# One sorted order of the rows by a single scan, 18 static gathers into a sorted buffer, and eight expert blocks unrolled

**Profile.** The page is one execution under the profiler, slowest core; times in us unless marked ns, Lnnn a source line. Parts: engine busy times, 40 slices in busy tenths (PEclk is TensorE's granted clock), DMA queues, the critical chain, the costliest instruction groups (busy, mean ns, idle before and its releaser), DMA issues.

```text
span 910.2 us, 16469 instructions
## 1 busy us (share of the span) xinstructions
PE 841.6 (92%) x4940; PEld 761.6 (84%) x4940; DVE 602.5 (66%) x1174; ACT 486.1 (53%) x929; POOL 111.1 (12%) x186
## 2 busy tenths in 40 slices
PE   5999999649999999999968999999999999999993
PEld 3878786348999999999967998988999997989992
DVE  6888895564455545454437777778777778777762
ACT  3557763214445544545326666666666666666651
POOL 3122111111100110110750000002000002000002
PEclk9999999857999999999969999999999999999998
DMA  6498883025535444544413212223211223221001
GB/s 134 98 217 183 196 183 82 1 78 195 171 122 164 155 160 140 170 156 129 125 31 134 70 48 70 70 70 106 81 57 59 69 70 108 78 66 49 23 1 69
DMA packets 116306, 95.34 MB, mean 105 GB/s; under 512 B 66760, under 2 KB 95464, under 8 KB 116256
## 3 DMA queue, kind: packets, MB, share of 16 engines
q1 hardware_dynamic: 109920, 78.81, 30.6%
q0 software_dynamic: 6336, 16.01, 5.6%
HBM read 85.32 MB, written 9.47 MB: 104 GB/s over the span
## 4 chain that ended last, share of the span: by engine, by line
PE 80%; DVE 7%; issue 5%; DMA 3%; ACT 2%; POOL 1%; DVEq 0%; ACTq 0%; POOLq 0%; SPq 0%
PE bank L710 23%; PE bank L712 23%; PE bank L711 23%; PE bank L613 2%; PE bank L592 2%; PE bank L666 2%; DMA xtok<-x_rows 2%; PE bank L703 1%; PE bank L601 1%; PE bank L763 1%; PE bank L576 1%; PE bank L682 1%; DVE shifted L1150 1%; DVE row_max L1147 1%; ACT probs L875 1%
## 5 line engine op out<-in xcount | busy, mean ns | idle before, releaser
L710 PE MATMUL bank<-yh,up_l 128*128 128x384 f32 x384 | 129.8, 338 | 3.1 <-DVE work L1421 2.0
L712 PE MATMUL bank<-yh,up_h 128*128 128x384 f32 x384 | 129.3, 337 | 0.0
L711 PE MATMUL bank<-yl,up_h 128*128 128x384 f32 x384 | 129.0, 336 | 0.0
L710 PE MATMUL bank<-dn_h,hid 128*128 128x512 f32 x288 | 114.3, 397 | 3.1 <-DVE hid L1414 2.9
L712 PE MATMUL bank<-dn_h,hid 128*128 128x512 f32 x288 | 113.6, 394 | 0.0
L711 PE MATMUL bank<-dn_l,hid 128*128 128x512 f32 x288 | 113.3, 393 | 0.0
L710 PE MATMUL bank<-xh,up_l 128*128 128x352 f32 x256 | 88.7, 346 | 8.9 <-issue 7.0
L1336 DVE TENSOR_TENSOR dn_l<-dn_raw,dn_h 128x512 fp32r<-128x512 f32 (+1 forms) x80 | 72.0, 901 | 29.1 <-ACT dn_h L936 28.3
L1019 ACT ACTIVATE work<-bank 128x384 f32<-128x384 f32 x96 | 47.1, 491 | 78.8 <-PE bank L712 74.3
L1031 ACT ACTIVATE work<-work 128x384 f32<-128x384 f32 x96 | 50.5, 526 | 68.3 <-DVE work L1409 68.3
L712 PE MATMUL bank<-xh,up_h 128*128 128x352 f32 x256 | 85.4, 334 | 0.0
(11 more groups left out here) (203 smaller groups left out, 1695.5 us busy)
## 6 DMA issues: line engine op xcount, KB each, us to landing
up_raw<-in_moe_w_dram SPq DMA_DIRECT2D x32, 512.0 KB
dn_raw<-in_moe_w_dram SPq DMA_DIRECT2D x32, 512.0 KB
up_raw<-in_moe_w_in_dram SPq DMA_DIRECT2D x24, 512.0 KB, 3.3
dn_raw<-in_moe_w_out_dram SPq DMA_DIRECT2D x24, 512.0 KB, 3.5
qn<-in_q_dram SPq DMA_DIRECT2D x32, 144.0 KB, 2.9
kn<-in_k_dram SPq DMA_DIRECT2D x32, 144.0 KB, 3.5
xtok<-x_rows SPq DMA_DIRECT2D x4, 1152.0 KB, 7.6
x_rows<-osb POOLq DMA_DIRECT2D x8, 288.0 KB, 4.1
```

What stands on the lines that cost most here:

```text
L710: mm(o, w[1], x[0], start=first, stop=False, skip_group_check=True)
L711: mm(o, w[0], x[1], start=False, stop=False, skip_group_check=True)
L712: return mm(o, w[0], x[0], start=False, stop=last, skip_group_check=True)
```

**Old kernel.**

| what | value |
|---|---|
| time, median of 3 runs | 928.22 us (921.9 to 928.47) |
| span of the profiled execution (its own time was not kept) | 910.2 us |
| TensorE busy over the span | 841.6 us (92%) |
| VectorE, ScalarE, GpSimd busy | 602.5, 486.1, 111.1 us |
| 145 to 165 us, logits: TensorE busy, granted clock | 19.85 of 20.00 us, 1.00 |
| 165 to 200 us, routing: TensorE busy, granted clock | 18.53 of 35.00 us, 0.63 |
| 230 to 440 us, expert blocks: TensorE busy, granted clock | 210.00 of 210.00 us, 1.00 |
| 454 to 470 us, in the last block: TensorE busy, transfers | 8.55 of 16.00 us, 1 GB/s |
| 458.20 to 464.40 us: TensorE busy, granted clock | 6.18 of 6.20 us, 0.50 |
| scatters of row numbers: issues on GpSimd | 24, from 436.6 to 468.2 us |

**Task.**

```python
x = attention(q, k, v)                       # windowed and dilated, 4 batches, to 2304 rows of 512
logits = normed(x) @ normed(expert_emb).T / tau        # 8 experts
expert_idx = argmax(logits, axis=1)
gate_w = softmax(logits)[row, expert_idx]
for e in range(8):
    mask = expert_idx == e
    h = maximum(x[mask] @ w1[e], 0)          # 512 -> 1024
    out[mask] = gate_w[mask, None] * (h @ w2[e])       # 1024 -> 512
h = out @ w_in                               # 512 -> 2048
return (h * cos(h)) @ w_out                  # 2048 -> 512
```

**Patch.** One running sum over experts and row tiles gives every row its place in the one sorted order of all rows. Two sets of products with bf16 masks turn the places into 18 tiles of 128 row numbers and, after them, of gates (in three bf16 parts). Eighteen gathers with fixed slots bring the sorted rows; they are scaled by the gate, transposed and kept whole in XS, from which every block takes its 352 columns at an offset read from the table. The row numbers of the gathers also serve the stores of the end, so nothing is scattered to DRAM and read back. The first eight blocks are written out in straight code on SP, PE, DVE and ACT; blocks beyond them stay in a loop. XS and the gathered rows lie in the memory of buffers of the last stage. The weights of block 0 are asked for right after the last rows of x, and their split into high and low parts (`expert_up_hi`, `expert_up_lo` and so on) stands inside the loop of the logits (G is its step).

```diff
+
+        def tile_at(b, f):
+
+            tile = 3 * (b + 1) + f - 2
+            return tile if 2 <= f <= 4 and tile < ST else None
...
+            def load_expert(b, e):
+
+                w1e = w1[bass.ds(e, 1)].rearrange("o (d p) f -> p (o d) f", p=P)
+                w2e = w2[bass.ds(e, 1)].rearrange("o (f p) n -> p (o f) n", p=P)
+                for j in range(PAIRSTEPS):
+                    sp.wait_ge(ex["up_lo"], b * PAIRSTEPS + j + 1)
+                    sp.dma_start(up_raw[j % 2][:], w1e[:, :, 256 * j:256 * j + 256]).then_inc(ex["up_in"][j % 2], 16)
+                    sp.wait_ge(ex["dn_lo"], b * PAIRSTEPS + j + 1)
+                    sp.dma_start(dn_raw[j % 2][:], w2e[:, 2 * j:2 * j + 2, :]).then_inc(ex["dn_in"][j % 2], 16)
+
             load_rows(B)
-
+            load_expert(0, 0)
             sp.wait_ge(table_ready, 1)
-
-            nblk = sp.value_load(table[0:1, 2, 0:1], min_val=1, max_val=NBLK)
-            with sp.Fori(0, NBLK) as b:
+            for b in range(1, SURE):
...
-            def gather():
-
-                for c in range(TBT):
-                    n = min(P, TB - c * P)
-                    pool.indirect_dma_start(out=xrow[:n, c, :], out_offset=None, in_=x_rows,
-                                            in_offset=bass.IndirectOffsetOnAxis(ap=ids_now[:n, c:c + 1], axis=0)).then_inc(gathered, 16)
...
-            pool.wait_ge(place_ready, 1)
-            for t in range(RT):
-                pool.indirect_dma_start(out=ids_rows, out_offset=bass.IndirectOffsetOnAxis(ap=place[:, t:t + 1], axis=0),
-                                        in_=numbers_4[:, t, :], in_offset=None).then_inc(ids_scattered, 16)
-            pool.wait_ge(ids_scattered, 16 * RT)
-            pool.dma_start(ids[:], ids_rows.rearrange("(t p) c -> p t c", p=P)).then_inc(ids_in, 16)
-            pool.wait_ge(ids_in, 16)
-            g.tensor_copy(id_now[:], ids[:, :, 0]).then_inc(ids_ready, 1)
             pool.wait_ge(ids_ready, 1)
+            for tile in range(ST):
+                if tile == SLOTS:
+                    pool.wait_ge(gates_ready, 1)
+                    g.memset(XS[:, :, N:], 0.0).then_inc(pad_ready, 1)
+                if tile >= SLOTS:
+                    pool.wait_ge(tile_tr, tile - SLOTS + 1)
+                pool.indirect_dma_start(out=xrow[:, tile % SLOTS, :], out_offset=None, in_=x_rows,
+                                        in_offset=bass.IndirectOffsetOnAxis(ap=id_now[:, tile:tile + 1], axis=0)).then_inc(tile_in[tile % SLOTS], 16)
...
             for t in range(RT):
                 if t % LANE_TILES == 0:
                     pe.wait_ge(lanes_ready, t // LANE_TILES + 1)
-                last = mm(bank[6][:, 0:2 * NB1 * TBT], in_lane[:, t, :], to_tile[:, t, :, :].rearrange("p a c -> p (a c)"),
+                last = mm(bank[6][:, 0:2 * ST], in_lane[:, t, :], to_row[:, t, :, :].rearrange("p a c -> p (a c)"),
                           start=t == 0, stop=t == RT - 1, skip_group_check=True)
-            last.then_inc(meta_done, 1)
+            last.then_inc(row_ids_done, 1)
+            pe.wait_ge(to_gate_ready, 1)
+            for t in range(RT):
+                last = mm(bank[7][:, 0:3 * ST], in_lane[:, t, :], to_gate[:, t, :, :].rearrange("p a c -> p (a c)"),
+                          start=t == 0, stop=t == RT - 1, skip_group_check=True)
+            last.then_inc(row_gates_done, 1)
...
+            def expert_block(i, u):
+
+                for f in range(FT):
+                    expert_up(i, u, f)
+                    if f >= 2:
+                        expert_dn(i, u, f - 2)
+                    elif u == 1:
+                        expert_dn(i, 0, FT + f - 2)
+                    elif not isinstance(i, int) or i > 0:
+                        expert_dn(i, 0, f - 2)
+                    if isinstance(i, int) and tile_at(2 * i + u, f) is not None:
+                        transpose_rows(tile_at(2 * i + u, f), 4 + (f + 2) % 4)
+
+            for tile in range(3):
+                transpose_rows(tile, tile)
+            for b in range(SURE):
+                expert_block(b // 2, b % 2)
...
+            for G in range(RT // 2):
+                act.wait_ge(xt_done, 2 * G + 1)
+                if G >= 2:
+                    act.wait_ge(lt_done, G - 1)
+                A(xT[G % 2][:, 0:2, :], bank[2 * (G % 2)][:, 0:4 * QT].rearrange("p (d c) -> p d c", d=2), ACT.Copy).then_inc(xt_out_a, 1)
+                if G == 2:
+                    expert_up_hi(0, 0)
+                if G == 5:
...
+            act.wait_ge(shifted_ready, 1)
+            A(lg[:, 3, :, :], lg[:, 2, :, :], ACT.Exp).then_inc(row_exp, 1)
+
+            def gate_rows(tile):
+
+                slot = tile % SLOTS
+                act.wait_ge(tile_in[slot], 16 * (tile // SLOTS + 1))
+                A(xrow[:, slot, :], xrow[:, slot, :], ACT.Copy, scale=gates[:, tile:tile + 1]).then_inc(tile_gated, 1)
...
+            act.wait_ge(gates_ready, 1)
+            for tile in range(3):
+                gate_rows(tile)
+            act.wait_ge(tile_out, 3)
+            for d in range(DT):
+                rows_hi(0, 0, d, 0)
...
+            def expert_block(i, u, nblk):
+
+                b = 2 * i + u
+                sure = isinstance(i, int)
+                for f in range(FT):
+                    unit = u * FT + f
+                    act.wait_ge(ex["up_mm"], i * 2 * FT + (unit + 5))
+                    act.wait_ge(ex["dn_mm"], i * 2 * FT + (unit + 1))
+                    A(hid[:, f % 4, 0, 0:TB], bank[4 + f % 4][:, 0:TB], ACT.Relu).then_inc(ex_h_hi, 1)
...
+                            expert_up_hi(i, J)
+                            expert_dn_hi(i, J)
+                        else:
+                            with act.If(i * 2 + (u + 1) < nblk):
...
+                            act.wait_ge(pad_ready, 1)
+                        start = act.value_load(table[0:1, 1, bass.ds(i * 2 + (u + 2), 1)], min_val=0, max_val=N)
+                        act.wait_ge(tile_out, tiles_for(b + 1) if sure else ST)
+                    if f in (5, 6):
+                        for d in (0, 1):
+                            rows_hi(i, u + 1, 2 * (f - 5) + d, start)
+
...
+                if G == 4:
+                    expert_up_lo(0, 0)
+                if G == 8:
+                    expert_dn_lo(0, 0)
             logits_out(RT // 2 - 1)
...
+            link(V.tensor_tensor_scan(base[:], running[:], tile_rows[:], 0.0, ALU.mult, ALU.add))
+            link(tt(lg[:, 0, :, :], bank[5][:QT, 0:RT * E].rearrange("p (t e) -> p t e", t=RT),
+                    base[:QT, 0:E * RT].rearrange("p (e t) -> p t e", e=E), ALU.add))
+            link(tt(lg[:, 1, :, :], lg[:, 0, :, :], onehot[:], ALU.mult))
+            link(V.tensor_reduce(small[:, 6, :], lg[:, 1, :, :], AX_X, ALU.add))
+            link(cp(place[:, 0, :], small[:, 6, :]))
+            link(ts(place[:, 1, :], place[:, 0, :], P - 1, None, ALU.bitwise_and))
+            link(ts(place[:, 2, :], place[:, 0, :], 7, None, ALU.arith_shift_right))
+
+
+            def over_tiles(x):
+                return x.unsqueeze(2).broadcast_to([QT, RT, ST])
+
+            link(tt(in_tile[:], over_tiles(place[:, 2, :]), tile_no[:].unsqueeze(1).broadcast_to([QT, RT, ST]), ALU.is_equal))
+            ts(to_row[:, :, 0, :], in_tile[:], row_no[:, 0:1], None, ALU.mult)
+            tt(to_row[:, :, 1, :], in_tile[:], over_tiles(first_no[:]), ALU.mult)
+            for t0 in range(0, RT, LANE_TILES):
+                tiles = slice(t0, t0 + LANE_TILES)
+                tt(in_lane[:, tiles, :], place[:, 1, tiles].unsqueeze(2).broadcast_to([QT, LANE_TILES, P]),
+                   lane_no[:].unsqueeze(1).broadcast_to([QT, LANE_TILES, P]), ALU.is_equal).then_inc(lanes_ready, 1)
+
+            dve.wait_ge(row_exp, 1)
+            link(V.tensor_reduce(small[:, 3, :], lg[:, 3, :, :], AX_X, ALU.add))
+            link(ts(small[:, 4, :], small[:, 3, :], 1e-9, None, ALU.add))
+            link(V.reciprocal(small[:, 5, :], small[:, 4, :]))
+            link(cp(gate_parts[:, 0, :], small[:, 5, :]))
+            link(tt(gate_rest[:, 0, :], small[:, 5, :], gate_parts[:, 0, :], ALU.subtract))
+            dve.wait_ge(row_ids_done, 1)
+            link(cp(gates[:], bank[6][:, 0:ST]))
+            tt(id_now[:], gates[:], bank[6][:, ST:2 * ST], ALU.add).then_inc(ids_ready, 1)
+            link(cp(gate_parts[:, 1, :], gate_rest[:, 0, :]))
+            link(tt(gate_rest[:, 1, :], gate_rest[:, 0, :], gate_parts[:, 1, :], ALU.subtract))
+            link(cp(gate_parts[:, 2, :], gate_rest[:, 1, :]))
+            for k in range(3):
+                last = tt(to_gate[:, :, k, :], in_tile[:], over_tiles(gate_parts[:, k, :]), ALU.mult)
+            last.then_inc(to_gate_ready, 1)
...
+            link(tt(row(rows_of), base[:, RT:E * RT + 1:RT], first_row, ALU.subtract))
+            link(tt(grid(over_caps, E, CAPS), row(rows_of).unsqueeze(2).broadcast_to([P, E, CAPS]), caps[:], ALU.is_gt))
```

(171 more changed lines are left out.)

295 lines of the change are left out of this document (85 added, 210 removed).

**After the run.** Slower: a run takes 2.0% more time than it did.

The changed kernel took 943.33 us (median of 4 runs, 943.24 to 943.45), the kernel before 927.61 us (921.9 to 928.47): a ratio of 1.0203, 95% interval 1.0173 to 1.0233. It is slower, where 14 us less were forecast. A ratio leaves out the executions that took over 1.5% more than the fastest of the same kernel.

The account below looks back on a forecast made before the run. TensorE was taken to bound the expert blocks, but not the routing before them nor the last block. Terms of 11.7 + 9 + 3.6 - 10 = 14 us less gave 914 us, 8 in 10 between 898 and 932.

Parts of the forecast that it names:

- The step that failed: Inside the expert blocks: transposes fall from 96 to 60, at 0.1 us each, a gain of 3.6 us.
- the matrix stage behind the experts: After the expert blocks: this stage is unchanged, with no gain or cost in the sum.
- The strongest way to slower: Last block's stops come from code not run before: 9 us stay, eight unrolled blocks may each stop 2.4 to 4.6 us: 950 us.
- The early split of the first weights: In the logits loop: ScalarE and TensorE stand for late weights, about 8 us, plus 2 us of lowered clock.
- The routing: Before the experts: row numbers ready near 184.4 us, experts start near 197.5 us, 11.7 us less.
- The scatters: Last block: 24 scatters of row numbers cause two stops, 2.38 and 4.64 us, and half clock; removing them gains 9 us.

**Why the prediction was wrong.**

**The main cause.** The change puts the split of the last two quarters of the next block's rows behind the split of the down weights. That split waits for a buffer that TensorE frees only at the end of the block, so rows that had been there for long came late. TensorE stopped for 3.43 us at the start of each block but the first, 24.0 us in all, and was granted half its clock for some us after each. With the rows alone put ahead of the weights again, the changed kernel took 905.27 instead of 943.33 us: 38.1 us. The blocks' own stretch shrank by the same 38.1 us, from 289.1 to 251.0. With one quarter of the rows put behind the weights in the old kernel, it took 948.09 against 923.49 us and showed seven stops of 2.90 us, 20.3 us in all. Straight code, the sorted buffer and the static gathers are therefore not what made the blocks slow.

**The step that failed: inside the blocks only a gain was counted.** The prediction took 3.6 us off the blocks for 36 fewer transposes and charged nothing for where operations now stand. The transposes did shrink as said, from 96 at 0.10 us to 60 at 0.11 (3.0 us). TensorE was busy for all of 230 to 440 us before; that held only because the rows of the next block stood ahead of each wait for a weights' buffer. The wait itself was in the page of the kernel before: there the high parts of the down weights (`dn_h`) waited 17.8 us for TensorE. The code of both kernels showed both positions. The Trainium skill, "PSUM — Partial Sum Buffer", section "Engine vs sequencer instructions", says that ScalarE's and VectorE's queues are strict FIFO; the trace agrees: on ScalarE the rows (`xh`) start at 240.15 us, behind the weights (`dn_h`) at 239.18, which had waited 4.43 us.

**The end of the straight code was not costed.** The prediction called the matrix stage behind the experts unchanged and put nothing for the way to it. TensorE there passed a loop whose blocks are all skipped, three turns with two branches each, and stood for 11.5 us. With the order and the early split put right, leaving that loop out of TensorE's program took the stop away, and the stretch from the first expert product to the last stage was 12.4 us shorter. In the kernel before the same three turns cost TensorE 0.74 us of idle time; there the loop's code had just been run. While TensorE stood, three transfers of 16 KB of instructions ran on queue 8; without the loop the trace has three fewer of them (23 against 26), and at the same place in the kernel before it has none. The Trainium skill, "Runtime: NRT & Kernel Launch", section "Instruction fetch mechanics", says that a taken branch to a target outside the small window of fetched instructions waits for a transfer, and that straight code is streamed in ahead. By that rule, the traces agree in direction (11.5 us with three such transfers, 0.74 us with none); no run here measured a single branch.

**The strongest way to slower was not what happened.** It said that code not run before might stop each of the eight blocks and bring 950 us. The time of 943.33 us came near that by luck, not by that cause: with the rows reordered, the same straight code ran eight blocks in 251.0 us, against 271.4 in the loop before, and no stop stood between the blocks. In that stretch 12 transfers of instructions ran on queue 8, so new code came in without a stop. Only behind the blocks did code that had not been run cost time.

**The early split of the first weights was right.** About 8 us of stop and 2 of lowered clock were predicted, for weights queued behind the last rows of x. The trace has a stop of 8.1 us and weights that land 8.53 us after their issue. With that split alone five steps later the changed kernel took 930.59 us, 12.7 less; the experts started 11.1 us earlier. The size, 10 us, was a little low.

**The routing was right.** Without that stop the experts were to start near 197.5 us, 11.7 us earlier than before. With the rows ahead of the weights and the first weights split later they started at 197.33 us, 11.9 us earlier, and the row numbers, forecast for 184.4 us, were ready at 183.4. In the changed kernel as it is, gain and cost cancel but for 1.4 us.

**The scatters were the right cause, with too small a size.** The term was 9 us, read from the same trace; there three steps of the last block took 26.25 us where undisturbed ones take 12.6, a loss of 13.6 us. With the scatters moved to the first block, the stops moved there (18.8 us lost) and the last block was free of them, at a time that hardly changed (ratio 1.0002, interval 0.9954 to 1.0049). So by the traces this part of the change is worth more than was predicted; no run took the scatters alone out of the kernel before.

**The sum.** From the traces: 38.1 for the order and 10.5 for the early split (the experts started at 207.82 us in the changed kernel and at 197.33 with both faults mended), less 11.9 in the routing and 20.4 inside the blocks (271.4 less 251.0: 13.6 scatters, 3.0 transposes, 3.8 not assigned), gives 16.3; 11.9 behind the blocks and 3.0 in the last stage make 31.2, against 31.1 between the spans. Of the 3.0, by estimate 1.7 are the clock: from 521.44 to 525.70 us the granted clock was 0.60 (0.40 of 4.26 us lost), where the same products had 1.00 before; the rest is not explained. The medians are only 15.7 us apart. What fills the difference is open: there is no trace of a slower execution of the kernel before. It fits that the cost of the scatters differs between traces (13.6 us; 18.8 when moved to the first block; some 20 with one quarter of the rows late), and that the kernel before ranged from 920.04 to 926.82 us in one set of runs, while the changed one kept within 943.24 to 943.45.

**What the change was worth.** Sorted gathers, no scatters and straight code, with the three faults taken out (rows behind the weights, the early split, the loop in TensorE's program), took 882.40 us, against 916.86 for the kernel before in the same set of runs (0.9634). Without that loop an input with more than eight blocks would not be served; with it, and the other two mended, the kernel took 895.07 us, against 923.49.

**What to carry to other kernels.**

When a step is moved within an engine's program, look at the waits that now stand ahead of it, not only at its length: what the next stage needs goes ahead of the refill of a buffer that the present stage still reads. A stage in which TensorE is busy all the time may have no slack in that order, so read the producers' idle times before calling a reorder free. When loops are written out and a loop stays behind them for the rare case, passing it has a price of its own, to be looked for in the idle time of each engine right behind.

**What the runs showed of the hardware.**

- A loop of three turns, its two blocks skipped each time and never run, cost TensorE 11.2 to 11.5 us in four traces, while three transfers of 16 KB of instructions ran on queue 8. That queue is taken for TensorE's, since its count fell by just these three when TensorE's program alone lost the loop. Over a loop whose code had been run, TensorE lost 0.74 us, with no such transfer. ScalarE passed the same turns with 2.4 us of idle time in the changed kernel and 2.3 in the kernel before, so it lost next to nothing by the new code.
- Straight code ran at full pace: with the rows reordered, eight blocks took 12 transfers of instructions on queue 8 and had no stop between them.
- While 24 scatters of 96 row numbers each were under way, TensorE, ScalarE and VectorE all slowed, mostly with no releaser that the profile can name ("issue" or "unknown queue"). In the worst 17 us, with the scatters in the first block, all transfers together moved 6 GB/s and TensorE was busy for 5.14 us. The way in which they do it is open. A lack of instructions on TensorE is not borne out: the kernel before has no transfer of instructions on queue 8 from 262.5 to 490 us, and both its stops (455.85 and 465.87 us) lie in that stretch.
- Each of the seven stops of 3.43 us between blocks brought TensorE from 2.4 to 1.2 GHz: the granted clock was 0.50 behind it and matmuls of 352 columns followed at 0.29 us instead of 0.16. Behind seven stops of 2.90 us, with one quarter of the rows late in the kernel before, it fell five times. The Trainium skill, "TensorE: Matmul & The Clock Gate", section "What's actually happening", names these two levels; the rows agree (0.29 / 0.16 is 1.8).
